# x times W_in as seven half-size products on 512-token chunks, in one piece

## The chip, the cores and the metric

The kernel runs on one core of a Trainium2 chip. The metric is the device time of one execution in microseconds (us). The core has a matrix engine (TensorE, written PE, its weight loads PEld), VectorE (DVE), ScalarE (ACT), GpSimd (POOL), and SyncE (SP), which here issues every transfer. Each runs its own program in order and waits for the others on semaphores.

## The reference

```python
def _attn_ref(q, k, v, tau):                        # q, k, v: 4 x 8 x 576 x 64
    scores = scale * np.matmul(q, k.transpose(0, 1, 3, 2))
    thresh = np.max(scores, axis=-1, keepdims=True) - tau
    scores = np.where(scores >= thresh, scores, -1000000000.0)
    scores = scores - np.max(scores, axis=-1, keepdims=True)
    attn = np.exp(scores)
    attn = attn / (np.sum(attn, axis=-1, keepdims=True) + 1e-09)
    return np.matmul(attn, v)
...
    h = x @ w_in                                    # 2304 x 512 by 512 x 2048
    g = h * np.clip(h + 3.0, 0.0, 6.0) / 6.0
    return g @ w_out                                # 2048 x 512
...
    h = x @ w_in                                    # the second layer, other weights
    g = h - np.tanh(h)
    return g @ w_out
```

Attention over 32 heads gives 2304 tokens of 512 features; two feed-forward layers with hidden width 2048 follow.

## The kernel before

**Precision.** Each operand of the large matmuls is split into a rounded part (hi, written by ACT as float32r) and the remainder (lo, by DVE or POOL). A product is three matmuls: hi by hi, hi by lo, lo by hi.

**Attention.** The 32 heads go as 16 pairs; the function pair(i, ...) stands once on each engine, and pairs() emits it. A pair has nine units of 128 queries: four of the even head, one shared by the two heads' tails, four of the odd head. In step w PE scores the unit after w (score, L401), turns the masked probabilities of unit w-1 (turn, L380), and multiplies those of unit w-2 by v (times_v, L411). Between them DVE takes scores and masks (L734, L749), and ACT exponentiates (L593) and copies the turned probabilities to probsT (L621). ACT rounds the next q and k in fixed steps: Q_STEP and K_STEP say that step 3 takes the next even head's q, step 5 its k, step 7 the next odd head's q (L599, L603). POOL makes the remainders of q and k (q_lo L323, k_lo L329), normalizes the last pair's rows (L336), and splits the first layer's weights, one block of W_in and one of W_out a pair (split_w, L346 and L348). SP loads all this in the order of its own pair; w_raw holds one weight block, so each load of it waits for the split of the one before.

**The layers.** Tokens go in chunks of 384, six to a layer, hidden features in 16 blocks f of 128. hidden(C, f) makes h for one block: 12 matmuls of 384 columns (L431). ACT applies the activation, DVE the gate, ACT rounds g, DVE makes its remainder (L685 or L688, L842 or L845, L693, L847). contract(C, f) multiplies g by W_out into the sums y_ps (L518, 12 matmuls of 384 columns, in layer one; L521, 9 of 512, in layer two). PE runs hidden two blocks ahead of contract. All weights, hi and lo, and all of x (xT) stay in on-chip memory. The second layer's weights replace the first's, block by block, during the first layer's last chunk.

## Time and profile before

| | us |
|---|---|
| median of 3 runs | 1167.92 (1167.55 to 1169.36) |
| the profiled execution | 1167.71 |
| its span, first to last instruction | 1165.9 |
| last attention matmul followed by the first of layer one | 353.2 |

Busy times: PE 1150.3, PEld 1102.8, DVE 582.1, ACT 498.2, POOL 225.8. The transfers moved 46.2 MB, 40 GB/s in the mean. The granted clock of PE is 1.00 in the mean. An engine's busy time is the sum of its instructions' durations where they don't overlap; matmuls are pipelined, so a matmul's own duration is longer than the distance to the next one, and the distance is what counts. In a timeline row the first number is the start, the second the time to the end of the last of the xN instructions, and the bracket says how long the engine stood idle before and who ended that.

### The profile page before, as it was taken

The page shows a single profiled execution, that of the slowest core. Times are in us where ns is not written, and L with a number is a line of the kernel's source. Part 1 is how long each engine was busy: PE and PEld are TensorE (multiplying, and loading weights), DVE is VectorE, ACT ScalarE, POOL GpSimd, SP SyncE. Part 2 cuts the span into 40 slices and gives each one's busy share as a digit, 9 for nine tenths or more (in the row PEclk, how much of TensorE's full clock was granted, in tenths as well). Part 3 has the DMA queues.
Part 4 walks back from the last instruction along what each step waited for, and adds up shares of the span by engine and source line. Part 5 has one row for each costly group of instructions (what it writes and reads, how often), then busy time and mean ns, then how long its engine had stood idle before and what let it go on. Part 6 is the DMA issues. An engine that isn't in the chain of part 4 may idle for free.

```text
span 1165.9 us, 20134 instructions
## 1 busy us (share of the span) xinstructions
PE 1150.3 (99%) x7200; PEld 1102.8 (95%) x7200; DVE 582.1 (50%) x1282; ACT 498.2 (43%) x866; POOL 225.8 (19%) x149
## 2 busy tenths in 40 slices
PE   6999999999999999999999999999999999999998
PEld 6999999999999999999999999999999999999897
DVE  6888988888883232333323236642323233232322
ACT  5777777777773232323223235522323232232321
POOL 4666666766740000000000000000000000000000
PEclk9999999999999999999999999999999999999999
DMA  4333333333310000000000003300000000000000
GB/s 113 92 99 101 98 90 95 96 89 95 105 51 28 1 1 1 1 0 0 0 0 0 0 18 118 118 10 1 28 1 27 0 0 27 0 27 0 28 1 28
DMA packets 29396, 46.20 MB, mean 40 GB/s; under 512 B 6576, under 2 KB 10672, under 8 KB 29360
## 3 DMA queue, kind: packets, MB, share of 16 engines
q1 hardware_dynamic: 29360, 45.71, 13.3%
q8 instruction: 23, 0.38, 0.1%
q14 instruction: 13, 0.11, 0.0%
HBM read 40.98 MB, written 4.72 MB: 39 GB/s over the span
## 4 chain that ended last, share of the span: by engine, by line
PE 95%; DVE 3%; issue 1%; DMA 0%; SPq 0%; ACT 0%; POOL 0%; POOLq 0%; DVEq 0%
PE h_ps L431 35%; PE y_ps L518 17%; PE y_ps L521 17%; PE turned L411 12%; PE turned L380 7%; PE scores L401 7%; DVE probs L749 2%; DVE probs L734 1%; DMA q_raw<-qT_dram 0%; POOL qq L323 0%; SPq L237 0%; ACT qq L599 0%; ACT expo L593 0%; DVE rows L822 0%; SPq L238 0%
## 5 line engine op out<-in xcount | busy, mean ns | idle before, releaser
L431 PE MATMUL h_ps<-x_hi,win_hi 128*128 128x384 f32 x768 | 259.5, 338 | 0.0
L431 PE MATMUL h_ps<-x_hi,win_lo 128*128 128x384 f32 x768 | 259.4, 338 | 0.0
L431 PE MATMUL h_ps<-x_lo,win_hi 128*128 128x384 f32 x768 | 259.1, 337 | 0.0
L847 DVE TENSOR_TENSOR g_lo<-g,g_hi 128x384 fp32r<-128x384 f32 x192 | 107.2, 558 | 284.6 <-ACT g_hi L693 284.6
L693 ACT ACTIVATE g_hi<-g 128x384 fp32r<-128x384 f32 x192 | 101.0, 526 | 297.2 <-PE y_ps L521 149.1
L411 PE MATMUL turned<-v_nat,probsT 128*128 128x65 f32 (+1 forms) x1440 | 177.6, 270 | 0.0
L411 PEld LDWEIGHTS turned<-v_nat,probsT 128*128 128x128 f32 x1440 | 172.1, 192 | 0.0
L431 PEld LDWEIGHTS h_ps<-x_hi,win_hi 128*128 128x128 f32 x768 | 144.2, 188 | 4.2
L431 PEld LDWEIGHTS h_ps<-x_lo,win_hi 128*128 128x128 f32 x768 | 144.2, 188 | 4.2
L749 DVE SCALAR_TENSOR_TENSOR probs<-probs,thresh,expo 128x576 f32<-128x576 f32 x144 | 143.0, 993 | 2.6 <-ACT expo L593 1.0
L431 PEld LDWEIGHTS h_ps<-x_hi,win_lo 128*128 128x128 f32 x768 | 144.1, 188 | 0.0
L593 ACT ACTIVATE expo<-probs,neg_max 128x576 f32<-128x576 f32 x144 | 111.5, 774 | 65.0 <-DVE probs L749 60.5
L734 DVE TENSOR_SCALAR_CACHE_REDUCE probs<-scores,consts 128x576 f32<-128x576 f32 x144 | 117.5, 816 | 37.9 <-PE scores L401 36.8
L518 PE MATMUL y_ps<-g_hi,wout_lo 128*128 128x384 f32 x384 | 129.8, 338 | 0.0
L518 PE MATMUL y_ps<-g_hi,wout_hi 128*128 128x384 f32 x384 | 129.8, 338 | 0.0
L518 PE MATMUL y_ps<-g_lo,wout_hi 128*128 128x384 f32 x384 | 129.8, 338 | 0.0
L845 DVE TENSOR_TENSOR g<-h_ps,g 128x384 f32<-128x384 f32 x96 | 53.4, 557 | 123.9 <-ACT g L688 123.9
L521 PE MATMUL y_ps<-wout_hi,g_lo 128*128 128x512 f32 x288 | 114.1, 396 | 0.0
L521 PE MATMUL y_ps<-wout_lo,g_hi 128*128 128x512 f32 x288 | 113.5, 394 | 0.0
L521 PE MATMUL y_ps<-wout_hi,g_hi 128*128 128x512 f32 x288 | 113.4, 394 | 0.0
L842 DVE SCALAR_TENSOR_TENSOR g<-g,h_ps 128x384 f32<-128x384 f32 x96 | 53.1, 553 | 119.1 <-ACT g L685 119.1
L621 ACT ACTIVATE probsT<-turned 128x640 f32<-128x640 f32 x144 | 100.1, 695 | 24.0 <-PE turned L380 24.0
(59 smaller groups left out, 1493.6 us busy)
## 6 DMA issues: line engine op xcount, KB each, us to landing
k_raw<-kT_dram SPq DMA_DIRECT2D x64, 144.0 KB, 2.8
v_nat<-v_dram SPq DMA_DIRECT2D x32, 162.5 KB, 2.3
q_raw<-qT_dram SPq DMA_DIRECT2D x32, 144.0 KB, 2.8
out_dram<-rows SPq DMA_DIRECT2D x18, 256.0 KB, 2.1
q_raw<-qT_dram SPq DMA_DIRECT2D x32, 128.0 KB, 2.5
w_raw<-w_in_dram SPq DMA_DIRECT2D x16, 256.0 KB, 2.7
w_raw<-w_out_dram SPq DMA_DIRECT2D x16, 256.0 KB, 2.6
win_raw<-w_in_dram SPq DMA_DIRECT2D x16, 256.0 KB, 2.9
```

Source lines behind the costliest of these rows:

```text
L380: last = pe.transpose(slot[:, j * P:(j + 1) * P], rows_of(j), ident[:])
L401: last = pe.matmul(scores[:, (par + w) % 2, h, 0:HALF], qq[:, at:at + P], kk[:, head, keys], start=(n == 0), stop=(n == len(passes) - 1))
L411: last = pe.matmul(slot[:, BANK + OCOL:BANK + OCOL + width], probsT[:, side, j * P:(j + 1) * P], values(j), start=(j == 0), stop=(j == QB ...
L431: last = pe.matmul(h_ps[:, f % 4, 0:CH], w[:, f, kb, :], x[:, kb, :], start=(kb == 0 and n == 0), stop=(kb == KB - 1 and n == 2))
L518: last = pe.matmul(y_ps[:, b, 0:CH], w[:, f, b * P:(b + 1) * P], gg[:, f % 2, :], start=first, stop=stop)
L521: last = pe.matmul(y_ps[:, b, :], gg[:, f % 2, b * P:(b + 1) * P], w[:, f, :], start=first, stop=stop)
L593: act.activation(expo[:], probs[:, w % 3, 0:SEQ], ACT.Exp, bias=neg_max[:, side:side + 1], scale=-1.0).then_inc(exp_done, 1)
L621: act.activation(probsT[:, side, :], slot[:, 0:PADDED], ACT.Copy).then_inc(probsT_ready, 1)
L693: act.activation(g_hi[:, f % 2, :], g[:, f % 2, :], ACT.Copy).then_inc(g_hi_ready, 1)
L734: dve.tensor_scalar(probs[:, w % 3, 0:SEQ].rearrange("p (a b) -> p a b", a=2), scores[:, side, :, 0:HALF], neg_scale, None, ALU.mult, ALU.min,
L749: dve.scalar_tensor_tensor(p, p, thresh[:, side:side + 1], expo[:], ALU.is_le, ALU.mult).then_inc(masked, 1)
L847: dve.tensor_tensor(g_lo[:, f % 2, :], gs, g_hi[:, f % 2, :].bitcast(F32), ALU.subtract).then_inc(g_lo_ready, 1)
```

## The change

x times W_in is done with Winograd's form of Strassen's scheme: x (transposed) and a weight block are cut in quarters, and instead of eight products of quarters there are seven of sums of quarters, with 15 additions in place of 4. The tokens go in four chunks of 512 and one of 256 per layer; a full chunk's halves are 256 tokens. The hidden features go in eight groups of 256. For a full chunk a group is seven products of six matmuls of 256 columns (product), in the order of PRODUCTS, all seven one after the other, and then both 128-feature halves of the contraction of the group before (contract). The 256-token chunk has no sums: 24 matmuls of 256 columns a group (hidden). q counts the groups, 80 in all.

- PSUM: four of the seven products add to a bank that holds an earlier one. ACT copies C11 out (copy_c11), DVE adds the rest in five additions (add_product).
- Weights: in the first chunk of a layer each group's four quarters (w_block) are loaded, four sums S1 to S4 are made, and seven operands, hi and lo, fill one of three slots; an eighth (a21) is kept for the short chunk. The slot is stored to memory (ws), and loaded from there in the later chunks. A slot is 128 x 2 x 7 x 256 float32, a21 128 x 2 x 256, a block 128 x 4 x 256.
- x: attention's output goes by way of x_stage to memory (xs), the first layer's output too (y1); each chunk is loaded (x_raw), its sums T1 to T4 are made and split (x_ops).
- Attention no longer loads and splits W_in; its last three pairs prepare the first chunk's x and the first block of weights.
- The remainder of g moves from DVE to POOL (split_g). The copies of y are shared by ACT and DVE. The second layer's W_out is loaded during the first layer's short chunk.

```diff
+GROUPS = 8
+FULL = 4
+WIDE = 512
+HALF_T = 256
+
+S1, S2, S3, S4, A11, A12, A22, A21 = range(8)
+B11, T2, T3, T1, B21, T4, B22 = range(7)
+PRODUCTS = ((A11, B11, 0), (S2, T2, 1), (S3, T3, 2), (S1, T1, 3), (A12, B21, 0), (A22, T4, 2), (S4, B22, 3))
+U2, U3, C22, C21, C12 = 1, 2, 3, 4, 5
...
+    xs = nc.dram_tensor("xs", [PAIRS, P, SEQ], F32, kind="Internal").ap()
+    y1 = nc.dram_tensor("y1", [P, KB, TOK], F32, kind="Internal").ap()
+    ws = [nc.dram_tensor(f"ws{n}", [GROUPS, P, 2, 8, HALF_T], F32, kind="Internal").ap() for n in range(2)]
...
-        win_hi = keep("win_hi", [P, FB, KB, P], F32R)
-        win_lo = keep("win_lo", [P, FB, KB, P], F32R)
         wout_hi = keep("wout_hi", [P, FB, D], F32R)
         wout_lo = keep("wout_lo", [P, FB, D], F32R)
-        xT = keep("xT", [P, KB, TOK])
-        xT_flat = xT[:].rearrange("p k t -> p (k t)")
+        slot = keep("slot", [P, 3, 2, 7, HALF_T], F32R)
+        a21 = keep("a21", [P, 2, HALF_T], F32R)
+        w_block = keep("w_block", [P, 4, HALF_T])
+        s_sum = keep("s_sum", [P, 4, HALF_T])
+        x_ops = keep("x_ops", [P, 7, 2, WIDE], F32R)
+        x_raw = keep("x_raw", [P, KB, WIDE])
+        t_sum = keep("t_sum", [P, 4, WIDE])
...
-            def load_w_in(i):
+            def load_w_out(i):
                 if not (isinstance(i, int) and i == 0):
-                    sp.wait_ge(w1_split, 2 * i)
-                sp.dma_start(w_raw[:], w1_in[bass.ds(i, 1)].rearrange("o p k c -> (o p) (k c)")
-                             ).then_inc(w1_loaded, 16)
+                    sp.wait_ge(w1_split, i)
+                sp.dma_start(w_raw[:], w1_out[bass.ds(i * P, P), :]).then_inc(w1_loaded, 16)
+
+            def store_x(j, parity):
+                sp.wait_ge(x_written, j + 1)
+                to = xs[j] if isinstance(j, int) else xs[bass.ds(j, 1)].rearrange("o p s -> (o p) s")
+                sp.dma_start(to, x_stage[:, parity, :]).then_inc(x_stored[parity], 16)
+
...
+            def load_block(q):
+                layer, _, _, p = place(q)
+                if BLOCK_BASE[q]:
+                    sp.wait_ge(a_lo_done, 4 * BLOCK_BASE[q])
+                src = (w1_in, w2_in)[layer]
+                for n in range(2):
+                    sp.dma_start(w_block[:, 2 * n:2 * n + 2, :].rearrange("p a c -> p (a c)"),
+                                 src[2 * p + n].rearrange("p k c -> p (k c)")).then_inc(block_loaded, 16)
+
+            def store_slot(q):
+                layer, _, _, p = place(q)
+                sp.wait_ge(a_lo_done, 4 * (BLOCK_BASE[q] + 1))
+                sp.dma_start(ws[layer][p][:, :, 7, :], a21[:].bitcast(F32)).then_inc(a21_stored, 16)
+                if BLOCK_BASE[q]:
+                    sp.wait_ge(a_stored, 16 * BLOCK_BASE[q])
+                sp.dma_start(ws[layer][p][:, :, 0:7, :], slot[:, q % 3].bitcast(F32)).then_inc(a_stored, 16)
+
+            def load_slot(q):
+                layer, _, c, p = place(q)
+                sp.wait_ge(a_stored, 16 * (BLOCK_BASE[GROUPS * CHUNKS * layer] + p + 1))
+                sp.wait_ge(a21_stored, 16 * (BLOCK_BASE[GROUPS * CHUNKS * layer] + p + 1))
+                sp.wait_ge(h_ready, H_BASE[q - 2])
+                if c < FULL:
+                    sp.dma_start(slot[:, q % 3].bitcast(F32), ws[layer][p][:, :, 0:7, :]
+                                 ).then_inc(slot_loaded[q % 3], 16)
+                else:
+                    sp.dma_start(slot[:, q % 3, :, 0:4, :].bitcast(F32), ws[layer][p][:, :, 4:8, :]
+                                 ).then_inc(slot_loaded[q % 3], 16)
+
...
-            load_w_in(0)
+            load_w_out(0)
 
             def pair(i, par, first, last):
+                if isinstance(i, int) and i == PAIRS - 3:
+                    load_x(0)
+                if isinstance(i, int) and i == PAIRS - 2:
+                    load_block(0)
                 if not first:
                     sp.wait_ge(o_ready, UNITS * i)
                 load_v(2 * i + 1, 1)
                 if not last:
                     load_qk(2 * i + 2, 0)
-                sp.wait_ge(w1_split, 2 * i + 1)
-                sp.dma_start(w_raw[:], w1_out[bass.ds(i * P, P), :]).then_inc(w1_loaded, 16)
-                if not last:
+                    load_w_out(i + 1)
                     load_qk(2 * i + 3, 1)
                     sp.wait_ge(o_ready, UNITS * i + TAIL_UNIT + 1)
                     load_v(2 * i + 2, 0)
-                    load_w_in(i + 1)
+                if not first:
+                    store_x(i - 1, 1 - par)
 
             pairs(sp, pair)
...
+            store_x(PAIRS - 1, 1)
+            load_block(1)
+            store_slot(0)
+            store_slot(1)
+            load_block(2)
...
+            for q in range(TOTAL):
+                layer, chunk, c, p = place(q)
+                if q + 2 < TOTAL and place(q + 2)[2]:
+                    load_slot(q + 2)
+                if p == 1 and chunk:
+                    store_y(chunk - 1)
+                if p == 2 and chunk + 1 < 2 * CHUNKS:
+                    load_x(chunk + 1)
+                n = q - GROUPS * FULL - 2
+                if n == -1:
+                    load_w2_out(0)
+                    load_w2_out(1)
+                if 0 <= n < GROUPS - 1:
+                    load_w2_out(2 * n + 2)
+                    load_w2_out(2 * n + 3)
+                if place(min(q + 2, TOTAL - 1))[2] == 0:
+                    store_slot(q + 2)
+                if place(min(q + 3, TOTAL - 1))[2] == 0:
+                    load_block(q + 3)
+
...
             def pair(i, par, first, last):
                 k_lo(2 * i + 1, 1)
                 if not first:
                     normalize(i - 1, 1 - par)
-                split_w(block_of(win_hi, i), block_of(win_lo, i), 2 * i)
                 if not last:
-                    pool.wait_ge(w1_split, 2 * i + 1)
+                    if first:
+                        pool.wait_ge(k_ready, 2)
+                    else:
+                        pool.wait_ge(o_normed, i)
                     q_lo(2 * i + 2, 0)
                     k_lo(2 * i + 2, 0)
-                split_w(block_of(wout_hi, i), block_of(wout_lo, i), 2 * i + 1)
+                if isinstance(i, int) and i == PAIRS - 3:
+                    for n in range(4):
+                        sum_x(n)
+                if isinstance(i, int) and i == PAIRS - 2:
+                    for n in range(3):
+                        split_x(n)
+                split_w(block_of(wout_hi, i), block_of(wout_lo, i), i)
                 if not last:
-                    pool.wait_ge(w1_split, 2 * i + 2)
+                    pool.wait_ge(w1_split, i + 1)
                     q_lo(2 * i + 3, 1)
+                if isinstance(i, int) and i == PAIRS - 2:
+                    pool.wait_ge(q_ready, 2 * i + 4)
+                    for n in range(3, 7):
+                        split_x(n)
+                if last:
+                    for n in range(4):
+                        sum_block(n)
+                    for n in range(4):
+                        split_piece(0, n)
 
             pairs(pool, pair)
...
+            def split_g(q, part):
+                fi = 1 - part
+                width = WIDE if is_full(q) else HALF_T
+                pool.wait_ge(g_hi_ready, 2 * q + part + 1)
+                pool.tensor_tensor(g_lo[:, q % 2, fi, 0:width], g[:, fi, 0:width],
+                                   g_hi[:, q % 2, fi, 0:width].bitcast(F32), ALU.subtract).then_inc(g_lo_ready, 1)
+
+            for n in range(3):
+                split_piece(1, n)
+            for q in range(TOTAL):
+                if q + 2 < TOTAL and place(q + 2)[2] == 0:
+                    for n in range(3):
+                        split_piece(q + 2, n)
+                for part in range(2):
+                    split_g(q, part)
...
+            def bank_free(q, k):
+                if k == 4:
+                    pe.wait_ge(c11_copied, COPY_BASE[q] + 1)
+                elif k == 5:
+                    pe.wait_ge(summed, SUM_BASE[q] + U3)
+                elif k == 6:
+                    pe.wait_ge(summed, SUM_BASE[q] + C22)
...
+            def product(q, k):
+                _, chunk, _, p = place(q)
+                a, b, bank = PRODUCTS[k]
+                if k == 0:
+                    group_ready(q)
+                if p == 0:
+                    pe.wait_ge(x_lo_done, X_BASE[chunk] + k + 1)
+                bank_free(q, k)
+                for kb in range(2):
+                    for n, (wp, xp) in enumerate(((0, 0), (0, 1), (1, 0))):
+                        last = pe.matmul(h_ps[:, bank, 0:HALF_T], slot[:, q % 3, wp, a, kb * P:(kb + 1) * P],
+                                         x_ops[:, b, xp, kb * HALF_T:(kb + 1) * HALF_T],
+                                         start=(k < 4 and kb == 0 and n == 0), stop=(kb == 1 and n == 2),
+                                         skip_group_check=True)
                 last.then_inc(h_ready, 1)
+
...
+            for q in range(1, TOTAL):
+                if is_full(q):
+                    for k in range(7):
+                        product(q, k)
+                    for part in range(2):
+                        contract(q - 1, part)
+                else:
+                    for part in range(2):
+                        hidden(q, part)
+                    for part in range(2):
+                        contract(q - 1, part)
+            for part in range(2):
+                contract(TOTAL - 1, part)
...
+            def round_piece(q, n):
+                hi, src = a_piece(q, 0, n)
+                if n == 0:
+                    act.wait_ge(block_loaded, 32 * (BLOCK_BASE[q] + 1))
+                    if q >= 3:
+                        act.wait_ge(h_ready, H_BASE[q - 2])
+                        if place(q - 3)[2] == 0:
+                            act.wait_ge(a_stored, 16 * (BLOCK_BASE[q - 3] + 1))
+                if n == 2 and BLOCK_BASE[q]:
+                    act.wait_ge(a21_stored, 16 * BLOCK_BASE[q])
+                if n == 3:
+                    act.wait_ge(s_summed, 4 * (BLOCK_BASE[q] + 1))
+                act.activation(hi, src, ACT.Copy).then_inc(a_hi_done, 1)
...
+            def between(q):
+                _, chunk, c, p = place(q)
+                if p == 0 and chunk:
+                    for n in x_operands(chunk, False):
+                        round_x(chunk, n)
+                if p == GROUPS - 1 and chunk + 1 < 2 * CHUNKS:
+                    for n in x_operands(chunk + 1, True):
+                        round_x(chunk + 1, n)
+                if q + 2 < TOTAL and place(q + 2)[2] == 0:
+                    for n in range(4):
+                        round_piece(q + 2, n)
...
+                    between(q)
+                    act.wait_ge(h_ready, H_BASE[q] + 5)
+                    activate(q, 0, slice(0, HALF_T), h_ps[:, 0, 0:HALF_T])
+                    act.wait_ge(summed, SUM_BASE[q] + C21)
+                    activate(q, 1, slice(0, WIDE), cs[:, 1:3, :].rearrange("p a t -> p (a t)"))
+                    act.wait_ge(summed, SUM_BASE[q] + C12)
+                    activate(q, 0, slice(HALF_T, WIDE), cs[:, 0, :])
+                    round_g(q, 0, 2)
+                    round_g(q, 1, 3)
...
+            def sum_block(q):
+                a11, a12, b21, a22 = (w_block[:, k, :] for k in range(4))
+                s1, s2, s3, s4 = (s_sum[:, k, :] for k in range(4))
+                base = 4 * BLOCK_BASE[q]
+                dve.wait_ge(block_loaded, 32 * (BLOCK_BASE[q] + 1))
+                dve.wait_ge(a_lo_done, base)
+                dve.tensor_tensor(s1, b21, a22, ALU.add).then_inc(s_summed, 1)
+                dve.tensor_tensor(s3, a11, b21, ALU.subtract)
+                dve.wait_ge(s_summed, base + 1)
+                dve.tensor_tensor(s2, s1, a11, ALU.subtract).then_inc(s_summed, 2)
+                dve.wait_ge(s_summed, base + 3)
+                dve.tensor_tensor(s4, a12, s2, ALU.subtract).then_inc(s_summed, 1)
+
+            def split_sums(q):
+                hi, src = a_piece(q, 0, 3)
+                lo, _ = a_piece(q, 1, 3)
+                dve.wait_ge(a_hi_done, 4 * (BLOCK_BASE[q] + 1))
+                dve.tensor_tensor(lo, src, hi.bitcast(F32), ALU.subtract).then_inc(a_lo_done, 1)
+
...
+                if is_full(q):
+                    dve.wait_ge(c11_copied, COPY_BASE[q] + 1)
+                    add_product(q, U2, 0, 2, u2[:], c11[:], 1)
+                    add_product(q, U3, U2, 3, u3[:], u2[:], 2)
+                    add_product(q, C22, U3, 4, cs[:, 2, :], u3[:], 3)
+                    if q == 0:
+                        sum_block(1)
+                        split_sums(1)
+                    between(q)
+                    gate(q, 1, 0, slice(0, HALF_T), bank(0))
+                    add_product(q, C21, 0, 6, cs[:, 1, :], u2[:], 2)
+                    add_product(q, C12, 0, 7, cs[:, 0, :], u2[:], 3)
+                    gate(q, 2, 1, slice(0, WIDE), cs[:, 1:3, :].rearrange("p a t -> p (a t)"))
+                    gate(q, 3, 0, slice(HALF_T, WIDE), cs[:, 0, :])
...
+                if q + 2 < TOTAL and place(q + 2)[2] == 0:
+                    split_sums(q + 2)
```

Left out: the counts that turn q into semaphore values, x's sums and splits (DVE's and POOL's sum_x and split_x are four additions and one subtraction for each operand, ACT's round_x one copy), and removed code.

## Rows read from the trace of the kernel before

**Rows 1.** The page: busy times, and the chain that ended last

```profile
PE 1150.3 (99%) x7200; PEld 1102.8 (95%) x7200; DVE 582.1 (50%) x1282; ACT 498.2 (43%) x866; POOL 225.8 (19%) x149
...
PE 95%; DVE 3%; issue 1%; DMA 0%; SPq 0%; ACT 0%; POOL 0%; POOLq 0%; DVEq 0%
```

**Rows 2.** Stages: length, busy us (instructions) of PE, PEld, DVE, ACT, POOL; clock, DMA share, GB/s

```profile
100.00:200.00 100.00, 99.18 (x845) 97.05 (x844) 88.22 (x224) 73.85 (x119) 67.74 (x43) 1.00 0.35 97
...
400.00:500.00 100.00, 100.00 (x568) 100.00 (x567) 33.69 (x63) 29.91 (x55) 0.00 (x0) 1.00 0.00 1
```

**Rows 3.** The chain, in attention and at the end: start, us, what

```profile
102.14 1.06 PE turned L411 x10
...
111.86 1.44 DVE probs L749
...
113.34 0.77 PE turned L380 x5
...
1156.20 6.31 PE y_ps L521 x27
```

**Rows 4.** Timeline of PE in one attention pair

```profile
116.13 1.23 PE L411 MATMUL turned<-v_nat,probsT 128*128 128x65 f32 x10
```

**Rows 5.** Timeline of SP's issues in that pair

```profile
104.45 0.34 SPq L270 DMA_DIRECT2D w_raw<-w_out_dram  x1
106.83 0.48 SPq L237 DMA_DIRECT2D q_raw<-qT_dram  x1
...
108.70 0.55 SPq L238 DMA_DIRECT2D q_raw<-qT_dram  x1
```

**Rows 6.** Timeline of ACT in that pair

```profile
109.14 0.67 ACT L603 ACTIVATE kk_hi<-k_raw 128x576 fp32r<-128x576 f32 x1
...
114.06 0.67 ACT L599 ACTIVATE qq<-q_raw 128x576 fp32r<-128x576 f32 x1
114.64 0.68 ACT L621 ACTIVATE probsT<-turned 128x640 f32<-128x640 f32 x1
```

**Rows 7.** Timeline of POOL in that pair

```profile
109.96 1.71 POOL L329 TENSOR_TENSOR kk_lo<-k_raw,kk_hi 128x576 fp32r<-128x576 f32 x1 [3.31 <-ACT kk_hi L603]
111.64 1.03 POOL L346 TENSOR_TENSOR wout_hi<-w_raw,consts 128x512 f32 x1
112.83 1.60 POOL L348 TENSOR_TENSOR wout_lo<-w_raw,wout_hi 128x512 f32 x1 [0.17 <-POOL wout_hi L346]
```

**Rows 8.** Timeline of PE at the start

```profile
7.35 0.58 PE L401 MATMUL scores<-kk_hi,qq 128*128 128x288 f32 x1 [7.35 <-DVE kk_lo L778]
...
10.21 0.44 PE L401 MATMUL scores<-kk_hi,qq 128*128 128x288 f32 x1
10.45 0.44 PE L401 MATMUL scores<-kk_lo,qq 128*128 128x288 f32 x1
...
12.04 0.29 PE L401 MATMUL scores<-kk_lo,qq 128*128 128x288 f32 x1
12.17 0.29 PE L401 MATMUL scores<-kk_hi,qq 128*128 128x288 f32 x1
```

**Rows 9.** Stages at the end, columns as in rows 2

```profile
1162.50:1164.90 2.40, 0.00 (x0) 0.00 (x0) 0.71 (x2) 0.00 (x0) 0.00 (x0) 1.00 0.86 322
1165.00:1165.90 0.90, 0.00 (x0) 0.00 (x0) 0.00 (x0) 0.00 (x0) 0.00 (x0) 0.50 0.00 0
```

**Rows 10.** The page's DMA issues: count, KB each, median us to landing

```profile
q_raw<-qT_dram SPq DMA_DIRECT2D x32, 128.0 KB, 2.5
...
win_raw<-w_in_dram SPq DMA_DIRECT2D x16, 256.0 KB, 2.9
```

**Rows 11.** Groups of instructions by line and shape: count, busy us, mean ns

```profile
L847 DVE TENSOR_TENSOR g_lo<-g,g_hi 128x384 fp32r<-128x384 f32 x192 | 107.2, 558 | 284.6 <-ACT g_hi L693 284.6
...
L826 DVE TENSOR_TENSOR win_lo<-win_raw,win_hi 128x512 fp32r<-128x512 f32 x16 | 11.1, 691 | 0.0
...
L705 ACT ACTIVATE win_hi<-win_raw 128x512 fp32r<-128x512 f32 x16 | 9.9, 618 | 0.0
```

605 lines of the change are left out of this document (365 added, 240 removed).

## The prediction

> **What bounds the kernel now.** I read the page's busy shares and chain, then windows by stage, then the chain inside the stages. PE is busy 99% of the span and carries 95% of the chain that ended last; DVE has 3% [rows 1]. The windows give two stages at full clock [rows 2]: attention, the first 350 us, where DVE is 88%, ACT 74% and POOL 68% busy; then the two layers, where PE has no gap and DVE and ACT stand at 30 to 34%. So PE's spacing is the price of the layers. There 568 matmuls of 384 columns take 100 us, 0.176 each [rows 2]; 27 of 512 take 6.31 us, 0.233 each [rows 3]. In attention matmuls of 288 columns come 0.13 apart [rows 8], and ten of 65 take 1.06 us [rows 3], far more than their columns: 0.106 looks like a floor that each weight load sets. From 288 up the spacing follows the columns, at 0.455 to 0.458 ns each.
>
> **The matmuls.** Before: 2304 for x times W_in, at 0.176 = 405.7 us. After: four full chunks of 8 groups of 42, in two layers, 2688; plus 2x8x24 = 384 in the short chunks; 3072 of 256 columns. The trace has none of 256. Bounds: 0.106 (the floor) and 0.132 (288 columns), 326 to 405 us. I take 0.117, columns times 0.457, since 256 is nearest to 288 and above the floor: 359.4, a gain of 46. Contraction with W_out: layer one's 1152x0.176 = 202.9 becomes 768x0.233 + 192x0.117 = 201.4; layer two keeps 864 of 512. Together **-48**. A full group then costs PE 42x0.117 + 24x0.233 = 10.5 us, a short one 5.6.
>
> The Trainium skill, "TensorE: Matmul & The Clock Gate", section "Back-to-back issue gap", has N/2.4 + 2.5 ns, 109 for 256, which would be 24 us less. The trace does not agree where it can be tested: 0.233 and 0.176 against its 216 and 162.5 ns.
>
> **Attention: SP's order.** Each pair loads one W_out block into the single w_raw. Before, SP issued it at 104.45, once W_in's block was split, then the odd head's q from 106.83 to 109.25 [rows 5]; ACT rounds that q at 114.06 [rows 6]. Now load_w_out(i+1) waits for the split of W_out's block i, and load_qk(2i+3) stands behind it on SP. POOL does that split only after k_lo(2i+2), which waits for ACT's rounding of k at 109.14: k_lo at 109.96, the split's two operations to 114.43 [rows 7]. W_in's split no longer stands ahead, but POOL idled 3.31 us before k_lo, so nothing moves forward. SP then issues W_out (0.34) and four q transfers 0.62 apart, the last at 116.7; 2.5 us to landing [rows 10] gives 119.2. ACT, in order, stands from 114.06, 5.1 us. Behind it are the copy of probsT at 114.64 and the next exponent. PE's probs times v at 116.13 [rows 4] needs that copy, which now ends at 119.2 + 0.7 + 0.7 = 120.6. PE stands 4.5 us; by then the exponent and mask behind the copy just serve its next transpose. The way from k's rounding to q's lies inside one pair, so each of the 15 pairs that load a next odd q pays again: **+67**. Bounds: 0 if PE had work in hand (the rows show 0.7 us of slack, 116.13 against 114.64 + 0.69 + 0.1), 77 if all 5.1 tell. W_in's two POOL operations go, but the mask that the chain shows slowed, 1.44 at 111.86 [rows 3], runs beside W_out's, which stay: no gain, at most 15x0.6 = 9.
>
> Clock: at the start 288-column matmuls come 0.24 apart, 1.2 GHz, still at 10.45, and 0.13 apart at 12.04, after a first one at 7.35 [rows 8]. At the end the grant was 1.00 to 1164.9 and 0.50 from 1165.0 [rows 9], 2.4 us after the last matmul [rows 3]. A pause of 4.5 us is longer, so I let the clock fall each time and PE run at half speed for 3.9 us (the middle of 3.1 and 4.7), half of it lost: 15x1.95 = **+29** (0 to 35).
>
> Pairs 13 to 15 prepare the first chunk. Four POOL sums in pair 13 and three splits in pair 14 stand ahead of W_out's split: 7 of about 1.5 [rows 7], 11 us on the same path. Four more splits put k_lo(31) 3 us late for PE; eleven more roundings on ACT, 0.6 each against some 0.4 of idle a step, 3; the last weight piece 1: **+18** (8 to 25). The copies of x go to a staging tile at the same cost, and its store has two pairs' time.
>
> **The weight pieces.** In the first chunk of each layer every group prepares a block. w_block is single: load_block(q+3) waits for a_lo_done, whose last count is DVE's split_sums at the end of group q, and its transfer stands behind store_slot(q+2) on SP's one queue. On ACT and DVE the block's work stands ahead of group q's activations and gates, on which PE's next group waits. So one loop holds all three. Durations scaled from [rows 6, 11]: DVE 0.43 for 256, 0.69 for 512, 1.23 for 1024; ACT 0.43, 0.62, 1.0. From the landing: four sums 1.7, rounding them 1.0, activation 0.43, gate 0.43, C21 0.43, wide activation 0.62, two gates 1.12, split 1.23 = 7.0; eight handovers of about 0.1 (0.04 from DVE to PE in rows 3, 0.15 from ACT to POOL in rows 6 and 7), 0.7 in all: 7.7.
>
> Then D, from a_lo_done to the landing: the slot is 1.84 MB, a21 0.26, the block 0.52. Output stores moved 322 GB/s at 0.86 busy [rows 9], 374 when full: 7.0 to 8.1 us for all. A lone 256 KB load takes 2.9 [rows 10], 2.1 of it not its bytes; issue adds 0.4: D = 10. If the load passed the store, two issues and 2.9: D = 4. No row has a load behind so long a store; I take the queue's order. The loop is 17.7 us against PE's 10.5.
>
> First layer, counted from its first product: products 2.8, turn 0.8 [rows 3], copies 1.1, then SP's store of the last x and load of block 1, landed at 9.2, prepared at 13.7. Slot 0's store lands at 15.5, slot 1's follows, block 2 behind it: 25. Five loops, and 3.9 from a landing to its first gate, put group 6 at 117; PE's own work would be there at 5.7 + 5x10.5 = 58. **+59**. Second layer: block 40 is prepared 8 us into group 38; then seven D (70), seven preparations (47, with W_out's splits between) and 3.9, against PE's own 71: **+58**. PE restarts cold after both, **+4**. With D = 4 they are 24 and 16.
>
> In "DMA: Bandwidth & Descriptors" of the Trainium skill, section "Anatomy of one DMA", a transfer issued from GpSimd takes 2.0 us + bytes/436e3: D would be 8.0, and thirteen of them 26 us less; the trace's 374 GB/s is lower. Its section "Queues, rings and completion order" has each engine take its ring's descriptors in order, which speaks for the queue; no row here decides it.
>
> **The rest.** In chunks 1 to 3 and 6 to 8 the first group's fifth product waits for DVE's split of its operand, which stands behind C22: PE is there at 2.8 us, served at 4.1, 6x1.3 = **+8** (0 to 15). The last store is 512 KB for 256: **+1**. At nothing: slot loads, issued two groups ahead (bare, 7 us a group); POOL's splits of g, two of 1.6, done 5 us before their contraction (bare, 3.2); C11's copy and the five additions, each over before its bank's next product (bare, 2.6); y's stores, with a chunk's time.
>
> **Sum.** The profiled execution took 1167.7, its span 1165.9; the median of the runs is 1167.9, the same. 1167.7 - 48 + 67 + 29 + 18 + 59 + 58 + 4 + 8 + 1 = 1364; I say **1360**.
>
> **Rivals.**
> (a) As summed: 0.70.
> (b) Loads pass the stores, D = 4: 77 less, 1287. For it: lone loads land in 2.9 us; against: one queue. 0.10.
> (c) Attention does not stall: 67, 29 and 11 less, 1257. It would need PE 5 us of other work in hand; against: the 0.7 us. 0.07.
> (d) DVE slows beside POOL: the mask of 576 columns took 1.44 beside it [rows 3, 7], where 512 take 0.69 [rows 11]. If the loop's sums and split double, 3 to 4 us in each of 12 loops, 1405; with matmuls at 0.132, 1450. 0.08.
> (e) The other side: a wait on SP does not hold the transfers behind it. Then q goes out at 106.83 as before, D is 3.3, the loop 11.0, and the layers lose 18 and 10: 1167.7 - 48 + 7 + 28 + 8 + 1 = 1164; it turns at D = 3.6, 13 us for each us of D. Against: SP's rows come in program order, each after its own wait [rows 5]. 0.05.
>
> With no change as within 0.2%, about what can be told apart here: faster 0.04, same 0.01, slower 0.95. The range holds (a) with its bounds, (b), and the near part of (d): 1280 to 1405; (c), (e) and the rest are left out.
>
> **What would show it.** Right: q's rounding waits about 5 us for its DMA once a pair, and PE's share in attention falls to about 0.8; pauses of PE of 7 us a group in each layer's first chunk, with block loads 9 to 11 us to landing; a clock below 1.00 in both; elsewhere groups of 10.5 us with 256-column matmuls 0.117 apart. Wrong: attention still ends near 350 us, block loads land in 3 to 4 us, or those matmuls come 0.13 apart.

## The result, and the profile after

The changed kernel takes **1398.01 us** (median of 4 runs, 1393.34 to 1407.41) against 1167.86 for the kernel before on the same chip: a ratio of 1.198, 95% interval 1.191 to 1.2045. The forecast was 1360, with a range of 1280 to 1405. The profiled execution took 1407.4 us, its span 1405.6; it is the longest of the four, 9.4 us above the median, and the stage times below are its own.

The page's busy shares and chain of the changed kernel, to be held against [rows 1]:

```profile
PE 1212.9 (86%) x7776; PEld 1122.2 (80%) x7776; DVE 662.0 (47%) x1511; ACT 558.0 (40%) x1009; POOL 426.9 (30%) x341
...
PE 64%; DMA 11%; DVE 7%; issue 5%; POOL 4%; SPq 4%; ACT 3%; ACTq 0%; POOLq 0%; DVEq 0%
```

PE had 95% of the chain and has 64% now; transfers, which had none, have 11%. PE is busy for longer, too, with fewer columns to multiply: part of its work ran at a lower clock.

The first product of x with W_in starts at 502.3 us, where the kernel before started at 353.0: attention is 149.3 us longer. The rest takes 903.3 instead of 812.9: the layers are 90.4 longer. The sum of the forecast had +114 and +82.

**Attention.** The same pair as in [rows 4 to 7], changed kernel, timelines of SP, ACT, PE and POOL:

```profile
118.06 0.34 SPq L356 DMA_DIRECT2D w_raw<-w_out_dram  x1
119.09 0.52 SPq L340 DMA_DIRECT2D q_raw<-qT_dram  x1
...
121.00 0.55 SPq L341 DMA_DIRECT2D q_raw<-qT_dram  x1
```

```profile
123.68 0.68 ACT L834 ACTIVATE qq<-q_raw 128x576 fp32r<-128x576 f32 x1 [6.10 <-DMA q_raw<-qT_dram]
124.27 0.69 ACT L856 ACTIVATE probsT<-turned 128x640 f32<-128x640 f32 x1
```

```profile
125.00 2.40 PE L645 MATMUL turned<-v_nat,probsT 128*128 128x65 f32 x10 [5.28 <-ACT probsT L856]
```

```profile
113.40 1.70 POOL L500 TENSOR_TENSOR kk_lo<-k_raw,kk_hi 128x576 fp32r<-128x576 f32 x1 [3.31 <-ACT kk_hi L838]
115.06 1.04 POOL L515 TENSOR_TENSOR wout_hi<-w_raw,consts 128x512 f32 x1
116.26 1.60 POOL L517 TENSOR_TENSOR wout_lo<-w_raw,wout_hi 128x512 f32 x1 [0.17 <-POOL wout_hi L515]
```

Read from the bottom: POOL ends W_out's split at 117.9; SP, which stood in front of it, issues W_out at 118.06 and the odd head's q behind it; ACT stands 6.10 us for that q and copies probsT behind it; PE stands 5.28 for probsT. The same k_lo of the next pair comes 31.4 us later, at 144.82; before, a pair took 21.3. Of the 10.1 us more the pause explains 5.3.

This pair is one of the longer ones. From pair to pair the same k_lo comes 30.2 us apart in the mean of the first 13 distances. PE's wait for probsT (us in total, times, longest):

```profile
PE turned L645 <- ACT probsT L856: 81.1, 15, 10.1
```

Thirteen of the 15 waits are of 4.3 to 5.3 us, 4.8 in the mean. The last two, in pairs 13 and 14, where the additions for x stand ahead of W_out's split, are of 10.1 and 8.6.

The other part is in the windows of that pair (columns as in [rows 2]):

```profile
122.00:124.00 2.00, 0.00 (x0) 0.00 (x0) 0.00 (x0) 0.32 (x1) 0.00 (x0) 1.00 0.61 164
124.00:126.00 2.00, 1.00 (x5) 1.00 (x5) 0.28 (x1) 2.00 (x4) 1.40 (x1) 0.64 0.92 264
126.00:128.00 2.00, 2.00 (x10) 2.00 (x10) 0.88 (x3) 1.55 (x3) 0.00 (x0) 0.50 0.09 28
...
134.00:136.00 2.00, 2.00 (x15) 2.00 (x15) 0.58 (x3) 1.09 (x2) 0.00 (x0) 0.80 0.82 239
136.00:138.00 2.00, 2.00 (x20) 2.00 (x19) 1.50 (x4) 0.70 (x1) 0.00 (x0) 1.00 0.09 35
```

The granted clock is 1.00 in the pause, falls to 0.50 (1.2 of 2.4 GHz) as PE starts again, and is back at 1.00 only in the last window, although PE has no gap from 125 on. In two microseconds PE does 10 matmuls at 0.50 and 20 at 1.00. In this pair that is about 10 us at half clock, about 5 of them lost, for a pause of 5.3. The length of that stretch changes from pair to pair: counted from PE's restart in windows of a quarter microsecond, it was 4.4 to 6.2 us after six of the 13 short pauses, 9.7 to 10.2 after six, and 14.2 after one; in some pairs the clock falls while PE still stands (0.54 from 336 to 338 us). The next lines show the shortest and the longest:

```profile
338.60:343.00 4.40, 4.40 (x20) 4.38 (x21) 2.06 (x6) 2.56 (x4) 2.18 (x2) 0.50 0.19 73
343.00:345.00 2.00, 2.00 (x19) 2.00 (x19) 1.50 (x6) 1.37 (x2) 0.08 (x2) 1.00 0.00 0
```

```profile
216.20:230.00 13.80, 13.80 (x63) 13.75 (x64) 6.48 (x18) 5.24 (x9) 3.41 (x3) 0.50 0.23 67
```

What the clock costs in all of attention can be read without the windows' clock. The matmuls up to the first product are the same 2876 in both kernels, and their busy time grows from 340.9 to 408.3 us (the stage before the change, then after it):

```profile
0.00:353.00 353.00, 340.87 (x2876) 332.85 (x2876) 304.60 (x777) 256.11 (x403) 224.53 (x148) 1.00 0.33 93
```

```profile
0.00:502.30 502.30, 408.33 (x2876) 397.51 (x2876) 299.64 (x774) 257.94 (x410) 186.48 (x135) 0.84 0.24 69
```

81 us of waits and 67 of slower work make 148 of the 149.

**The layers.** One loop of the first chunk, by the chain (start, us, what), from the end of one split to the next:

```profile
531.59 1.15 DVE slot L1133
...
532.76 0.53 SPq L390
...
533.33 0.62 SPq L393
...
533.99 0.62 SPq L384
...
534.65 7.23 DMA w_block<-w_in_dram
...
541.90 0.42 DVE s_sum L1122
...
543.03 1.38 DVE s_sum L1127
...
548.46 1.15 DVE slot L1133
...
551.51 8.46 DMA w_block<-w_in_dram
```

A block's load goes out behind the slot's store (L390, L393) and lands 7.2 to 8.5 us later; its sums, the group's activations and gates and the split follow in one line, and only then goes the next load. From transfer to transfer it is 16.9 us here and 17.4 in the mean of the chunk's last five loads (the forecast: 17.7, with PE's own work at 10.5). The last of the sums, L1127, takes 1.38 where L1125, of the same shape, takes 0.43: POOL is splitting its pieces then. That is rival (d) in small, 1 us a loop; the last section has what speaks for POOL as the cause.

Where nothing waits, the groups show the new price of the matmuls (chain, to be held against [rows 3]):

```profile
628.53 5.04 PE h_ps L683 x42
633.57 5.60 PE y_ps L730 x24
```

5.04 / 42 = 0.120 us for 256 columns, 5.60 / 24 = 0.233 for 512.

### The profile page after: what moved, and what is told of

It is laid out like the page before. It is cut to its first block, busy times and chain, and to the rows that moved or that the text cites. A ratio compares the mean times of both kernels' runs of the same rounds, so it can differ in the third digit from the quotient of the medians.

```text
span 1405.6 us, 21375 instructions
## 1 busy us (share of the span) xinstructions
PE 1212.9 (86%) x7776; PEld 1122.2 (80%) x7776; DVE 662.0 (47%) x1511; ACT 558.0 (40%) x1009; POOL 426.9 (30%) x341
## 4 chain that ended last, share of the span: by engine, by line
PE 64%; DMA 11%; DVE 7%; issue 5%; POOL 4%; SPq 4%; ACT 3%; ACTq 0%; POOLq 0%; DVEq 0%
PE h_ps L683 19%; PE y_ps L734 12%; PE y_ps L730 12%; PE turned L645 9%; DMA w_block<-w_in_dram 7%; PE scores L635 5%; PE turned L614 4%; DMA q_raw<-qT_dram 3%; PE h_ps L707 3%; POOL wout_lo L517 2%; DVE s_sum L1127 1%; SPq L340 1%; DVE probs L1029 1%; POOL wout_hi L515 1%; DVE slot L1133 1%
## 5 line engine op out<-in xcount | busy, mean ns | idle before, releaser
L683 PE MATMUL h_ps<-x_ops,slot 128*128 128x256 f32 x2688 | 360.6, 296 | 92.7 <-DVE g L1097 45.1
L683 PEld LDWEIGHTS h_ps<-x_ops,slot 128*128 128x128 f32 x2688 | 355.3, 205 | 103.4 <-POOL a L555 64.8
L595 POOL TENSOR_TENSOR g_lo<-g,g_hi 128x512 fp32r<-128x512 f32 (+1 forms) x160 | 193.3, 1229 | 525.8 <-ACT g_hi L934 525.8
L614 PE MATMUL turned<-ident,probs 128*128 128x128 f32 x720 | 121.1, 305 | 5.6 <-DVE probs L1029 4.3
L730 PE MATMUL y_ps<-g_hi,wout_hi 128*128 128x512 f32 (+1 forms) x320 | 120.5, 377 | 2.1 <-POOL g_lo L595 2.1
L635 PE MATMUL scores<-kk_hi,qq 128*128 128x288 f32 x320 | 114.1, 370 | 7.3 <-DVE kk_lo L1058 7.3
L730 PE MATMUL y_ps<-g_hi,wout_lo 128*128 128x512 f32 (+1 forms) x320 | 120.2, 376 | 0.0
L730 PE MATMUL y_ps<-g_lo,wout_hi 128*128 128x512 f32 (+1 forms) x320 | 120.1, 375 | 0.0
L614 PEld LDWEIGHTS turned<-ident,probs 128*128 128x128 f32 x720 | 98.2, 158 | 12.4 <-DVE probs L1029 8.6
L635 PE MATMUL scores<-kk_lo,qq 128*128 128x288 f32 x320 | 100.3, 326 | 0.0
L934 ACT ACTIVATE g_hi<-g 128x512 fp32r<-128x512 f32 (+1 forms) x160 | 86.9, 582 | 27.2 <-DVE g L1097 14.5
```

Of the source, the lines that this page charges most:

```text
L595: pool.tensor_tensor(g_lo[:, q % 2, fi, 0:width], g[:, fi, 0:width], g_hi[:, q % 2, fi, 0:width].bitcast(F32), ALU.subtract).then_inc(g_lo ...
L614: last = pe.transpose(slot[:, j * P:(j + 1) * P], rows_of(j), ident[:])
L635: last = pe.matmul(scores[:, (par + w) % 2, h, 0:HALF], qq[:, at:at + P], kk[:, head, keys], start=(n == 0), stop=(n == len(passes) - 1))
L683: last = pe.matmul(h_ps[:, bank, 0:HALF_T], slot[:, q % 3, wp, a, kb * P:(kb + 1) * P], x_ops[:, b, xp, kb * HALF_T:(kb + 1) * HALF_T], st ...
L730: last = pe.matmul(y_ps[:, b, 0:width], w[:, f, b * P:(b + 1) * P], gg[:, q % 2, fi, 0:width], start=(first and n == 0), stop=(end and n = ...
L934: act.activation(g_hi[:, q % 2, fi, 0:width], g[:, fi, 0:width], ACT.Copy).then_inc(g_hi_ready, 1)
```

## The experiments

The theory: two places in SP's program order make the loss. In attention the odd q stands behind load_w_out's wait, and PE pays for the pause and then for the clock; in the layers the block's load stands behind the slot's store. Rivals: attention lengthens because POOL, ACT or DVE have too much to do; the block loop is bound by the work on a block and not by its transfer; the half clock after the pause is not what costs.

**The odd q ahead of W_out.** In the loop over pairs, SP:

```diff
-                    load_w_out(i + 1)
                     load_qk(2 * i + 3, 1)
                     sp.wait_ge(o_ready, UNITS * i + TAIL_UNIT + 1)
                     load_v(2 * i + 2, 0)
+                    load_w_out(i + 1)
```

> One line of SP moved: load_w_out(i+1) goes behind load_qk(2i+3) and load_v(2i+2), as W_in's load stood before. Theory (SP's wait for W_out's split holds the odd head's q): PE's waits for probsT, 81.1 us in 15 times, vanish, the clock stays at 1.00 in attention, and the first product comes at 360 us (353 plus some 8 for the first chunk's operands) instead of 502; about 1398 - 141 = 1257 us. Rival (POOL's and ACT's new work or the stores of x slow attention): the waits move elsewhere, the first product comes after 450, total above 1340.

Measured: 1270.11 us, ratio 1.0871 (1.0843 to 1.09). The first product starts at 367.25 instead of 502.3, the layers take the 903 us that they took. In the stage of [rows 2] PE is busy and clocked as before the change:

```profile
100.00:200.00 100.00, 99.36 (x848) 97.45 (x847) 87.97 (x226) 74.21 (x119) 49.97 (x32) 1.00 0.32 94
```

One line's place in SP's program is worth 128 us by the medians (the expectation had 141). The engines' work is the same, so the load on POOL, ACT or DVE is not the cause.

**The block's load ahead of the slot's store.** Here, and once ahead of the loop:

```diff
+                if place(min(q + 3, TOTAL - 1))[2] == 0:
+                    load_block(q + 3)
                 if place(min(q + 2, TOTAL - 1))[2] == 0:
                     store_slot(q + 2)
-                if place(min(q + 3, TOTAL - 1))[2] == 0:
-                    load_block(q + 3)
```

> SP issues the next block's load ahead of the store of the slot; the waits of both are the same. Theory (the load stands behind 2.1 MB of store in one queue): the block's load lands in 2.9 to 3.3 us instead of 7.3, the loop of the first chunks falls from 16.9 to about 11.2 us, and thirteen loops give back 5.7 us each: 1398 - 74 = 1324. Rival (queue order does not count, the transfers share bandwidth): landing stays at 6 to 7 us, total above 1380.

Measured: 1318.02, ratio 1.1293 (1.1262 to 1.1323). The page's issues (count, KB each, median us to landing) of the changed kernel, and then of this one:

```profile
ws<-slot SPq DMA_DIRECT2D x16, 1792.0 KB, 7.3
...
w_block<-w_in_dram SPq DMA_DIRECT2D x32, 256.0 KB, 7.3
```

```profile
ws<-slot SPq DMA_DIRECT2D x16, 1792.0 KB, 7.2
...
w_block<-w_in_dram SPq DMA_DIRECT2D x32, 256.0 KB, 2.9
```

The store takes as long as it did; the load behind it took the store's time. The layers take 826.0 us instead of 903.3, 77 less. The edit does not touch attention, yet attention is 13 us shorter in this profiled execution (first product at 489.1): PE waits 80.7 us there, as long as before, and its busy time is 396.5 instead of 408.3. So the time at half clock differs by some 12 us between two executions of the same attention. The Trainium skill, "DMA: Bandwidth & Descriptors", section "Queues, rings and completion order", says that each engine takes its ring's descriptors in order; the trace agrees, 7.3 us to landing behind the store and 2.9 ahead of it.

**Both.**

> Both moves. Theory (two independent places): the gains add, 1398 - 141 - 74 = 1183 us, within 15. Rival (one hides the other, for instance because the clock is lost anyway): 30 us or more above that sum. The kernel before stands at 1168; by the theory what is left over it is the start of both layers and 8 us of late operand splits, less the 41 us that the fewer columns give at the 0.120 us that a 256-column matmul took.

Measured: 1192.01, ratio 1.0214 (1.0186 to 1.0241); the first product at 363.7, in layer one a block's load every 11.2 us. The two savings, 128 and 80, add up: 206 went. What is left over the kernel before is 24 us; the experiments from the sixth on look for it.

**The wait put into the kernel before.** The unchanged computation, with its W_in load moved ahead of the odd q, so that this q stands behind POOL's split there, too:

```diff
                 if not last:
+                    load_w_in(i + 1)
                     load_qk(2 * i + 3, 1)
                     sp.wait_ge(o_ready, UNITS * i + TAIL_UNIT + 1)
                     load_v(2 * i + 2, 0)
-                    load_w_in(i + 1)
```

> The kernel before with one line moved: the load of the next W_in block, which waits for the split of this pair's W_out, goes ahead of the odd head's q. Nothing else of the change is in it. Theory (this order alone makes the loss in attention, with the clock that falls in the pause): each of 15 pairs takes 31.4 instead of 21.3 us, 1168 + 15 x 10.1 = 1319 us, the layers stay at 813 us. Rival (the new transfers and POOL work are needed for it): below 1200.

Measured: 1307.71, ratio 1.1202 (1.1155 to 1.1248): 140 us from one moved line, with none of the new arithmetic. The waits of ACT and PE (us in total, times, longest) in this kernel:

```profile
ACT qq L599 <- DMA q_raw<-qT_dram: 85.5, 17, 6.0
...
PE turned L411 <- ACT probsT L621: 70.4, 15, 5.2
```

15 pauses of 4.7 us make 70, half of the 140. The other half is the clock: the page's clock row shows 7 and 8 tenths all through attention, and PE's busy time there is 409.9 us instead of 340.9, 69 more for the same matmuls. So the pause costs about twice its length here as well.

**Matmuls into the pause.** The second unit's score is computed nine times over in pairs 1 to 15, which puts work into PE's pause and takes no wait away:

```diff
+                    for _ in range(times):
-                    for n, (kk, head, at) in enumerate(passes):
+                        for n, (kk, head, at) in enumerate(passes):
...
-                                score(w + 1, par)
+                                score(w + 1, par, 9 if w == 0 and not first else 1)
```

> The changed kernel with one edit: in pairs 1 to 15 the score of the second unit is computed nine times over (each time the same values into the same bank), some 8 x 0.53 = 4.2 us more matmuls a pair, placed just ahead of the place where TensorE pauses for the odd head's q. Theory: the pause costs twice, 5.3 us of idle and about 4.8 us of work at half clock after it, and the half clock comes from the idle stretch. With matmuls in the pause the clock stays at 1.00, a pair shrinks from 31.4 to about 26.6 us although it holds more work, and the time is about 1398 - 15 x 4.8 = 1326 us (1315 to 1345), first product near 430. Rival: the slowness after the pause has another cause (transfers, the ACT backlog): the clock's record aside nothing is won, and the 4.2 us are hidden or added: 1398 to 1460. The wait of ScalarE for q_raw shrinks by about the 4.2 us that the work before it takes longer; that alone decides nothing.

Measured: 1352.78, ratio 1.1608 (1.1547 to 1.1669): 45 us less for 4.2 us more work a pair. ACT's wait stayed, PE's became short (timelines, then windows):

```profile
114.30 0.68 ACT L835 ACTIVATE qq<-q_raw 128x576 fp32r<-128x576 f32 x1 [6.16 <-DMA q_raw<-qT_dram]
```

```profile
115.63 1.33 PE L646 MATMUL turned<-v_nat,probsT 128*128 128x65 f32 x10 [1.10 <-ACT probsT L857]
```

```profile
112.00:114.00 2.00, 2.00 (x17) 2.00 (x17) 0.00 (x0) 0.00 (x0) 0.00 (x0) 1.00 0.55 135
114.00:116.00 2.00, 0.90 (x8) 0.66 (x7) 0.82 (x2) 1.70 (x3) 0.94 (x1) 1.00 0.94 316
116.00:118.00 2.00, 2.00 (x20) 2.00 (x19) 1.50 (x4) 1.64 (x4) 0.46 (x1) 1.00 0.08 31
```

The clock stays at 1.00, and a pair takes 26.9 us (k_lo at 103.95 and at 130.89) instead of 31.4, close to the 26.6 expected. In the mean of the pairs it is 26.4 instead of 30.2, a gain of 3.8 us and not of the 4.8 that the expectation took from one pair. The first product comes at 445.8, 56.5 us earlier than in the one profiled execution of the changed kernel and 43 earlier than in the second experiment's, which has the same attention. The total misses the expectation of 1326, and its upper end of 1345 by 8: besides the smaller gain a pair, the long pauses of pairs 13 and 14 are only filled in part (5.9 and 5.0 us of them stay), and there the clock still falls (0.88 from 371 to 427 us). That the half clock costs nearly as much again as the pause is shown; that the transfers or ACT's backlog make the slowness behind the pause is ruled out.

**What is left of the 24 us.** The next kernels all start from the one with both moves. In it PE waits 15.7 us at the start of layer one and 14.5 for operands of x. At the change of layer PE stands 12.7 us between 765 and 815 us (the expectation below says about 17); 7.9 of them are among the waits for x. The edits: (1) block 1's load and slot 0's store ahead of the last store of x; (2) in full groups the gates first, and the next block's rounding, sums and splits behind them; (3) six operands of x instead of four made a group early; (4) x's sums at the fifth group of a plain chunk.

All four:

> The version with both SyncE reorderings (1192 us) plus four edits: block 1 is loaded and slot 0 stored ahead of the last rows of x; in the full groups ScalarE, VectorE and GpSimd do the gates and the split of the gated values first and the next-but-one block's sums and splits behind them; six x operands instead of four are made a group early; the next chunk's x sums come at the fifth group of a plain chunk instead of the seventh. Of the 1192, TensorE waits about 15.7 us at the start of layer one, about 17 us at the change of layer, 14.5 us for x operands, and the block loops run at 11.1 where TensorE's own work is 10.64. Theory: these are waits of order and not of throughput, so about 12 + 13 + 8 + 7 us go and the time is near 1152 (1143 to 1165), about 1.4% under the kernel before the change. Rival: at the change of layer VectorE, ScalarE and GpSimd are full, whatever the order (29.75 us of VectorE work in 40), and the waits move without shrinking: 1175 to 1190. A second rival: the later sums end after TensorE wants the block, and each block loop gets longer: over 1195.

The second alone:

> The version with both SyncE reorderings (1192 us) with only the second edit of the four: gates and their split first, the block's sums and splits behind them. If the order inside a group is what holds the block loops at 11.1 us and part of the change of layer, 1192 falls by 7 (14 groups x 0.5) to 17 us: 1175 to 1185. If the chain from a block's landing to its split is what sets the period, putting it later makes the loops longer: above 1195.

The first, third and fourth:

> The version with both SyncE reorderings (1192 us) with the other three edits of the four and not the order inside a group: block 1 ahead of x's last rows, six x operands early, x sums earlier in the plain chunk. If the 15.7 us at the start of layer one and the 14.5 us for x operands are waits of their own, 12 and 8 us go: about 1172 (1165 to 1180). If they are only shifted into the block loops behind them, 1187 to 1192.

Measured: 1185.2 (ratio 1.0165, 1.0114 to 1.0216), 1197.85 (1.0263, 1.0217 to 1.031) and 1181.82 (1.012, 1.0074 to 1.0167). The theory held for part of the waits on x only: from 500 to 750 us PE has no gap left in the third of these kernels, the wait at the start of layer one fell from 15.7 to 11.3, and of the 20 us expected 10 came.

```profile
500.00:750.00 250.00, 250.00 (x1589) 225.83 (x1588) 98.11 (x211) 89.11 (x172) 60.84 (x52) 1.00 0.54 190
750.00:810.00 60.00, 43.64 (x294) 41.21 (x293) 39.25 (x65) 28.55 (x59) 21.24 (x21) 0.89 0.61 220
```

The time at the change of layer stayed in every one of them, as the first rival had it: PE stands 15.5 to 17.1 us between 765 and 815, where it stood 12.7; the waits for x there came back as others. Edit 2 was wrong. Alone it cost some 6 us: the blocks' loads come every 11.5 us in layer one and every 12.5 in layer two, instead of 11.2 and 11.7. The cause may be that the block's sums now stand behind the gates in the loop; that was not tried by itself. Among the other edits the loads come as often with it as without it, and its 3.4 us there are not clear of the noise.

From the third kernel on, then: (A) the second W_out's splits leave groups 38 to 40 for 34 to 37 and 41 to 44; (B) five operands of the second layer's first x are made in groups 37 and 38; (C) edit 2 in the first group of each layer alone; (D) POOL's sums and splits of the first x go into its idle gaps in pairs 13 to 15.

> The version with both SyncE reorderings, block 1 ahead of x's last rows, and earlier x operands and sums (1181.8 us), plus four moves. A: the splits of the second W_out leave the two plain groups ahead of the second layer (38, 39) and its first group, and come at groups 34 to 37 and 41 to 44. B: of the x operands of the second layer's first chunk, the five that the plain chunk does not read are made at its groups 5 and 6. C: in the first group of each layer the next-but-one block's rounding, sums and splits come behind the gates. D: GpSimd's sums and splits of the first x go into its idle gaps of pairs 13 to 15 instead of ahead of W_out's split and the next q. Of the 1181.8, TensorE waits 11 us at the start of layer one, about 16 at the change of layer and some 10 in pairs 13 to 15. Theory: these are waits of order, so 7 (C) + 10 (A, B) + 9 (D) go: near 1156 (1148 to 1166), about 1% under the kernel before the change. Rival: the pieces moved land on other full groups or pairs and the waits come back there: 1170 to 1182.

> The same without D: moves A, B and C alone. Theory: 1181.8 - 17 = near 1165 (1158 to 1172), the first product still near 368 us. Rival: the change of layer is bound by two blocks that must be loaded and prepared in two short plain groups, whatever else is moved, and only C helps: 1172 to 1182.

Measured: 1182.27 with all (ratio 1.01, 1.008 to 1.0121), 1190.15 without D (1.0182, 1.016 to 1.0203). D did what was expected: the first product comes at 357.9, against 366.2 without D and 368.4 in the kernel that both start from. A to C lost where 17 us should have been won: the layers take 819.9 and 821.5 us in the two profiled executions, 816.4 in that of the kernel they start from, and by the ratios the loss without D is some 7 us. SP's timeline of the first of the two tells a part of why:

```profile
806.57 0.80 SPq L390 DMA_DIRECT2D w_block<-w_in_dram  x2
...
807.99 0.61 SPq L399 DMA_DIRECT2D ws<-slot  x1
808.65 1.25 SPq L458 DMA_DIRECT2D wout_raw<-w_out_dram  x2
```

The W_out loads of groups 41 to 44 had come to stand behind the slot's store (the chain shows 8.12, 7.95 and 7.77 us to landing), and ACT's rounding and DVE's split of them hold the gates. PE's wait for those gates:

```profile
PE h_ps L701 <- DVE g L1127: 11.8, 3, 4.4
```

The last kernel issues the loads ahead of the store:

```diff
+                n = q - GROUPS * FULL
+                if n in W2_AT[:-1]:
+                    load_w2_out(2 * W2_AT.index(n) + 2)
+                    load_w2_out(2 * W2_AT.index(n) + 3)
                 if place(min(q + 2, TOTAL - 1))[2] == 0:
                     store_slot(q + 2)
-                n = q - GROUPS * FULL
-                if n in W2_AT[:-1]:
-                    load_w2_out(2 * W2_AT.index(n) + 2)
-                    load_w2_out(2 * W2_AT.index(n) + 3)
```

> The version with moves A to D (1182.3 us), with one line moved on SyncE: in the second layer's first groups the loads of the second W_out stand ahead of the store of the slot instead of behind it. Behind the store they took 7.95 and 7.77 us to land, and TensorE waited 7.6 us twice over for the gates that stood behind their rounding on ScalarE. Theory: it is the store ahead of a load in the one queue again, as with the weight blocks; the loads land in about 3 to 4 us, the 7.6 us go, and the time is near 1174 (1169 to 1178), the ratio to before 1.000 to 1.008. Rival: ScalarE and VectorE are full there and the wait stays: 1180 to 1184.

Measured: **1173.74**, ratio 1.0061 (1.0036 to 1.0085), inside the expected range. By the ratios the kernel is 4.6 us faster for the move. Of the three waits for the gates about half went:

```profile
PE h_ps L701 <- DVE g L1127: 5.7, 3, 2.3
```

(The expectation says "7.6 us twice over"; 7.6 is the sum of the last two of the three waits before.)

This is the best version found and still 0.6% slower than the kernel before. In its profiled execution the layers take 813.7 us, where the kernel before took 812.9; the other 5.6 us lie ahead of the first product (358.6 against 353.0):

```profile
0.00:358.60 358.60, 345.47 (x2875) 336.66 (x2875) 306.55 (x773) 257.64 (x410) 195.75 (x135) 1.00 0.33 97
358.60:1172.30 813.70, 785.37 (x4904) 705.75 (x4902) 367.78 (x738) 302.05 (x599) 244.09 (x206) 0.98 0.58 208
```

In the layers PE is busy for 785.4 us instead of 809.4, 24 less, and stands for 28.3 instead of 3.5. Counted from the distances the new matmuls should save 38; a part of the difference is work at half clock after the waits (0.92 from 745 to 835 us), the rest was not traced. Why the waits are left is argued from the program only: seven products in one piece need their blocks split before the first product, and the two short groups ahead of layer two have no time for it. That no order would hide them is not shown.

## Why the prediction came out as it did

The direction and the mechanisms held: nearly all of the loss is two places in SP's order, as summed in rival (a), and 1398 lies inside the range. The sizes did not all hold. Term by term, for the profiled execution (span +239.7 us, where the medians differ by 230):

| term | forecast, us | shown, us | by |
|---|---|---|---|
| matmuls | -48 | -38 | 3072 x 0.120 - 405.7, contraction -1 |
| q behind W_out: pauses | +67 | +72 | 15 x 4.8 |
| clock after them | +29 | +67 | PE's busy time in attention, 408.3 against 340.9; +56 in the second experiment's execution |
| pairs 13 to 15 | +18 | +10 to +14 | first product at 363.7 and 367.25 against 353.0 where the q does not wait; 9 here, what the two long pauses have beyond 4.8 |
| block loads behind stores | +77 of +121 | +77 | layers 903.3 and 826.0, the moved load |
| the rest of the layers | +53 | +51 | 90.4 - 77 + 38 |

The step that was mis-sized most is the clock's: "I let the clock fall each time and PE run at half speed for 3.9 us". It did fall each time; the half speed lasted 4.4 to 14.3 us, 8.9 in the mean of the 15, and the cost of 56 to 67 us lies above the upper bound of 35, too. The 3.9 was read at the kernel's start, from matmuls of 288 columns one behind the other [rows 8]. The work behind the pauses is another (products of 65 columns, turns of 128, scores of 288), but it is the same behind each of the short ones, so the work alone does not set the length. What does stays open. Its miss of 27 to 38 us is most of what the sum of 1364 lacks, 34 to the median and 43 to the profiled execution.

The pause itself was sized well: 4.8 us in the mean for 4.5. In the pair shown ACT stood 6.1 us, not 5.1, because the last of the four q transfers was issued 3.1 us after the split's end, not 2.3, and landed 2.7 later, not 2.5; PE stood 5.3.

The second is the price of 256 columns. "256 is nearest to 288 and above the floor" was right as a choice, but the spacing does not fall in proportion to the columns down to 256: 0.120 against 0.13 for 288 and 0.176 for 384. That is 10 us of the gain. The formula of the Trainium skill, "TensorE: Matmul & The Clock Gate", section "Back-to-back issue gap", which is for a matmul by itself, gives 109 ns here; the trace, where each matmul has its weight load, does not agree, with 120.

The loop was right: 16.9 us in the one shown and 17.4 in the mean, against 17.7, of which 9.1 and 10.4 against 10 from the split's end to the landing and 7.73 against 7.7 from there to the next split. "I take the queue's order" was the decision that mattered, and the moved load shows it: rival (b) is not how this queue works. Rival (c) fell with PE's 15 waits, rival (e) with SP's rows. Rival (d) is there with 1 us in a loop.

That the rest of the layers agrees within 2 us is partly luck. The x operands cost 20.3 us where 8 were summed: six of PE's seven waits for them took 6.7 together, near the 1.3 forecast for each, and one that was not forecast took 13.6, at the change of layer, where they stand behind blocks and W_out's splits. So what else is in that row came out some 14 us lower than forecast. The sum for layer two also counts seven preparations as 47 us where its own 7.7 for one makes 54.

## What to carry to other kernels

A removed load can be the cheap part of a change and its place in the issuing engine's order the dear one: for each wait that moves, list what is queued behind it and who waits for that, and put the transfers that something waits for ahead of the ones that nothing waits for, stores above all. A pause of the matrix engine in every iteration may have to be counted about twice, once for itself and once for the clock after it: here 4.8 us made a pair 8.9 us longer. One iteration of a trace is not enough to size that second part; take the mean of many. When arithmetic is saved on the bounding engine, ask whether the others can deliver the same results in the shorter time; here the 38 us counted were not enough to pay for the handovers, even in the best order found.

## What the runs showed of the hardware that was not expected

After a pause of 4.3 to 5.3 us the granted clock stayed at 0.50 for 4 to 14 us of uninterrupted work (0.50 from 126 to 134 us after one pause, from 216.2 to 230 after another), where matmuls at the kernel's start were at full distance after 3.1 to 4.7. Two executions of the same attention differed by 12 us of PE's busy time through it. Only filling the pause kept the clock at 1.00.

VectorE's fourth sum of 256 columns took 1.38 us while POOL was splitting, and 0.43 in the kernel with all four edits, at its first block, where POOL stood idle from 371 to 373.3 us; a sum later in that kernel, started while POOL was at work, took 1.53:

```profile
372.63 0.43 DVE L1131 TENSOR_TENSOR s_sum<-w_block,s_sum 128x256 f32<-128x256 f32 x1
...
392.89 1.53 DVE L1129 TENSOR_TENSOR s_sum<-s_sum,w_block 128x256 f32<-128x256 f32 x1
```

The kernel before lost 140 us, 12%, to one moved line on SyncE.
